# A logarithm's constant as an immediate, and the softmax's 1e-9 as an eighth tap, in a convolution with a rational feed-forward layer

## The edit

ScalarE's Ln takes its bias as a number in the instruction, and the tensor one_eps goes with its memset and its semaphore. The buffer taps gets eight columns for a head in place of seven. The eighth is set to 1e-9 once, at the start, in both buffers; the softmax's sum then runs over all eight, which adds 1e-9, and the addition (L639 in the tiles, L527 at the start) is taken out, with its semaphore. Every other access to the taps takes the first seven of each eight. The raw taps keep their seven columns.

```diff
+    SLOTS = TAPS + 1
-        one_eps = sb("one_eps", [P, 1])
-        taps = [sb(f"taps{n}", [P, TAPW]) for n in range(2)]
+        taps = [sb(f"taps{n}", [P, NH * SLOTS]) for n in range(2)]
+        def raw_heads(buf):
+            return buf[:, :].rearrange("p (n k) -> p n k", k=TAPS)
+
+        def with_eps(buf):
+            return buf[:, :].rearrange("p (n k) -> p n k", k=SLOTS)
+
         def per_head(buf):
-            return buf[:, :].rearrange("p (n k) -> p n k", k=TAPS)
+            return with_eps(buf)[:, :, 0:TAPS]
...
             def tap_exp(buf, done):
-                act.activation(buf[:, :], buf[:, :], ACT.Exp).then_inc(done, 1)
+                act.activation(per_head(buf), per_head(buf), ACT.Exp).then_inc(done, 1)
...
-            act.wait_ge(eps_ready, 1)
...
-                act.activation(slot(den, g), slot(den, g), ACT.Ln, bias=one_eps[:, 0:1]).then_inc(ln_ready, 1)
+                act.activation(slot(den, g), slot(den, g), ACT.Ln, bias=1.0 + 1e-6).then_inc(ln_ready, 1)
...
-            dve.memset(one_eps[:, :], 1.0 + 1e-6).then_inc(eps_ready, 1)
+            for n in range(2):
+                dve.memset(with_eps(taps[n])[:, :, TAPS:SLOTS], 1e-9).then_inc(tap_eps, 1)
...
             def pre_softmax_end(s, parity):
 
+                dve.wait_ge(tap_eps, 2)
                 dve.wait_ge(pre_exp, s + 1)
-                dve.tensor_reduce(out=tap_sum[parity][:, :], in_=per_head(taps[parity]), op=ALU.add,
+                dve.tensor_reduce(out=tap_sum[parity][:, :], in_=with_eps(taps[parity]), op=ALU.add,
                                   axis=AX.X).then_inc(pre_sum, 1)
                 dve.wait_ge(pre_sum, s + 1)
-                dve.tensor_scalar(tap_sum[parity][:, :], tap_sum[parity][:, :], 1e-9, None,
-                                  ALU.add).then_inc(pre_eps, 1)
-                dve.wait_ge(pre_eps, s + 1)
...
                     if taps_ahead and q == 4:
                         dve.wait_ge(exp_ready, t + 1)
-                        dve.tensor_reduce(out=tap_sum[1 - odd][:, :], in_=per_head(taps[1 - odd]), op=ALU.add,
+                        dve.tensor_reduce(out=tap_sum[1 - odd][:, :], in_=with_eps(taps[1 - odd]), op=ALU.add,
                                           axis=AX.X).then_inc(sum_ready, 1)
                         dve.wait_ge(sum_ready, t + 1)
-                        dve.tensor_scalar(tap_sum[1 - odd][:, :], tap_sum[1 - odd][:, :], 1e-9, None, ALU.add).then_inc(eps_added, 1)
-                        dve.wait_ge(eps_added, t + 1)
```

More of the change, by code:

```diff
@@ L157, in conv_rational_ffn @@
         wi_lo_ready = sem("wi_lo_ready")
-        eps_ready = sem("eps_ready")
         pre_max = sem("pre_max")
         pre_sum = sem("pre_sum")
-        pre_eps = sem("pre_eps")
+        tap_eps = sem("tap_eps")
         pre_inv = sem("pre_inv")
@@ L169, in conv_rational_ffn @@
         sum_ready = sem("sum_ready")
-        eps_added = sem("eps_added")
         inv_ready = sem("inv_ready")
@@ L377, in tile @@
                         pool.wait_ge(max_ready, t + 1)
-                        pool.tensor_tensor(per_head(taps[1 - odd]), per_head(taps_raw[1 - odd]),
+                        pool.tensor_tensor(per_head(taps[1 - odd]), raw_heads(taps_raw[1 - odd]),
                                            over_taps(tap_max[1 - odd]), ALU.subtract).then_inc(sub_ready, 1)
@@ L509, in _ @@
             dve.memset(xwin[1][:, 0:(HALO - TOK) * D], 0.0).then_inc(halo_zero, 1)
-            dve.memset(one_eps[:, :], 1.0 + 1e-6).then_inc(eps_ready, 1)
+            for n in range(2):
+                dve.memset(with_eps(taps[n])[:, :, TAPS:SLOTS], 1e-9).then_inc(tap_eps, 1)
             def pre_softmax_start(s, parity):
                 dve.wait_ge(taps_loaded[parity], after_dmas(s, parity))
-                dve.tensor_reduce(out=tap_max[parity][:, :], in_=per_head(taps_raw[parity]), op=ALU.max,
+                dve.tensor_reduce(out=tap_max[parity][:, :], in_=raw_heads(taps_raw[parity]), op=ALU.max,
                                   axis=AX.X).then_inc(pre_max, 1)
                 dve.wait_ge(pre_max, s + 1)
-                dve.tensor_tensor(per_head(taps[parity]), per_head(taps_raw[parity]), over_taps(tap_max[parity]),
+                dve.tensor_tensor(per_head(taps[parity]), raw_heads(taps_raw[parity]), over_taps(tap_max[parity]),
                                   ALU.subtract).then_inc(pre_sub, 1)
             def pre_softmax_end(s, parity):
+                dve.wait_ge(tap_eps, 2)
                 dve.wait_ge(pre_exp, s + 1)
-                dve.tensor_reduce(out=tap_sum[parity][:, :], in_=per_head(taps[parity]), op=ALU.add,
+                dve.tensor_reduce(out=tap_sum[parity][:, :], in_=with_eps(taps[parity]), op=ALU.add,
                                   axis=AX.X).then_inc(pre_sum, 1)
                 dve.wait_ge(pre_sum, s + 1)
-                dve.tensor_scalar(tap_sum[parity][:, :], tap_sum[parity][:, :], 1e-9, None,
-                                  ALU.add).then_inc(pre_eps, 1)
-                dve.wait_ge(pre_eps, s + 1)
                 dve.reciprocal(tap_inv[parity][:, :], tap_sum[parity][:, :]).then_inc(pre_inv, 1)
@@ L631, in tile @@
                         dve.wait_ge(taps_loaded[1 - odd], after_dmas(t + 3, 1 - odd))
-                        dve.tensor_reduce(out=tap_max[1 - odd][:, :], in_=per_head(taps_raw[1 - odd]), op=ALU.max,
+                        dve.tensor_reduce(out=tap_max[1 - odd][:, :], in_=raw_heads(taps_raw[1 - odd]), op=ALU.max,
                                           axis=AX.X).then_inc(max_ready, 1)
```

## The program it belongs to

```python
w = weight_gen - np.max(weight_gen, axis=-1, keepdims=True)
w = np.exp(w)
w = w / (np.sum(w, axis=-1, keepdims=True) + 1e-09)
out = np.einsum('bshk,bskhg->bshg', w, x_unf)        # 7 taps, 8 heads of 24 channels

h = x @ w_in
P = a[0] + a[1] * h + a[2] * h**2 + a[3] * h**3
Q = 1.0 + np.abs(b[0]) * np.abs(h) + np.abs(b[1]) * h**2
g = P / (Q + 1e-06)
return (g @ w_out).astype(np.float32)
```

## Where the time went without the edit

| what | value |
|---|---|
| time, median of 3 runs | 1422.62 us (1420.06 to 1422.70) |
| profiled execution: its own time | 1420.86 us |
| its span | 1419.1 us, 19150 instructions |
| PE busy | 1307.0 us (92%) |
| ACT busy | 1270.7 us (90%), 1030 instructions |
| DVE busy | 1214.8 us (86%), 872 instructions |
| POOL busy | 1036.6 us (73%), 672 instructions |
| DMA | 107 GB/s in the mean |

### Profiler output for the unedited kernel

The page is one execution under the profiler, slowest core; times in us unless marked ns, Lnnn a source line. Parts: engine busy times, 40 slices in busy tenths (PEclk is TensorE's granted clock), DMA queues, the critical chain, the costliest instruction groups (busy, mean ns, idle before and its releaser), DMA issues.

```text
span 1419.1 us, 19150 instructions
## 1 busy us (share of the span) xinstructions
PE 1307.0 (92%) x6912; PEld 1178.2 (83%) x6912; DVE 1214.8 (86%) x872; ACT 1270.7 (90%) x1030; POOL 1036.6 (73%) x672
## 2 busy tenths in 40 slices
PE   0279999999999999999999999999999999999997
PEld 0268898888898888889888888988888888888897
DVE  2988898899889889989888998988988898898775
ACT  1278999999999999999999999999999999999995
POOL 1878787787878778878777887877788787787210
PEclk9889999999999999999999999999999999999999
DMA  2534444534544544454454354445345445533432
GB/s 89 144 90 110 103 117 114 128 85 107 131 94 114 125 117 88 115 120 105 109 131 107 87 126 108 117 109 131 87 102 131 97 117 120 119 83 81 100 68 67
DMA packets 35486, 152.21 MB, mean 107 GB/s; under 512 B 3992, under 2 KB 10260, under 8 KB 35472
## 3 DMA queue, kind: packets, MB, share of 16 engines
q0 software_dynamic: 18432, 100.67, 34.9%
q1 hardware_dynamic: 16752, 51.36, 10.5%
q10 hardware_dynamic: 288, 0.00, 0.0%
HBM read 38.78 MB, written 12.58 MB: 36 GB/s over the span
## 4 chain that ended last, share of the span: by engine, by line
PE 62%; ACT 25%; issue 7%; DVE 4%; DMA 2%; SPq 0%; ACTq 0%; DVEq 0%
PE ops L690 33%; PE hps L680 28%; ACT num L479 7%; ACT beta L474 6%; ACT den L452 6%; ACT den L471 4%; DMA xwin<-in_x 2%; ACT out_sb L446 2%; PE hps L665 1%; DVE gate L543 1%; DVE conv L554 1%; ACT den L455 1%; DVE gate L605 0%; DVE wi_lo L561 0%; DVE num L621 0%
## 5 line engine op out<-in xcount | busy, mean ns | idle before, releaser
L690 PE MATMUL ops<-wo,gate 128*128 128x192 f32 x4096 | 702.2, 327 | 41.7 <-ACT out_sb L446 35.8
L690 PEld LDWEIGHTS ops<-wo,gate 128*128 128x128 f32 x4096 | 676.0, 191 | 69.8 <-issue 48.5
L621 DVE TENSOR_TENSOR num<-num,hps 128x1536 f32<-128x1536 f32 (+1 forms) x192 | 301.6, 1571 | 153.4 <-ACT num L479 153.4
L327 POOL TENSOR_TENSOR conv<-conv,prod 128x768 f32<-128x768 f32 (+2 forms) x192 | 395.2, 2058 | 15.0
L605 DVE SCALAR_TENSOR_TENSOR gate<-num,coef,den 128x1536 f32<-128x1536 f32 (+1 forms) x192 | 375.0, 1953 | 2.6 <-issue 1.6
L323 POOL TENSOR_TENSOR prod<-xwin,taps 128x768 f32<-128x768 f32 (+2 forms) x192 | 336.7, 1754 | 3.4
L624 DVE SCALAR_TENSOR_TENSOR num<-num,coef,hps 128x1536 f32<-128x1536 f32 (+1 forms) x192 | 314.2, 1637 | 6.8
L346 POOL DMA_DIRECT2D den<-beta x128 | 112.7, 881 | 265.8 <-ACT beta L474 260.3
L479 ACT ACTIVATE num<-hps,coef 128x1536 f32<-128x1536 f32 (+1 forms) x192 | 287.8, 1499 | 0.0
L452 ACT ACTIVATE den<-den,one_eps 128x1536 f32<-128x1536 f32 (+1 forms) x192 | 277.8, 1447 | 0.0
L471 ACT ACTIVATE den<-hps,absb 128x1536 f32<-128x1536 f32 x128 | 196.6, 1536 | 77.1 <-PE hps L680 70.5
(11 more groups left out here) (52 smaller groups left out, 766.5 us busy)
## 6 DMA issues: line engine op xcount, KB each, us to landing
den<-beta POOLq DMA_DIRECT2D x128, 768.0 KB, 5.6
xwin<-in_x SPq DMA_DIRECT2D x30, 960.0 KB
out<-out_sb SPq DMA_DIRECT2D x32, 384.0 KB, 3.8
taps_raw<-in_weight_gen SPq DMA_DIRECT2D x32, 112.0 KB, 3.9
wo<-in_moe_w_out SPq DMA_DIRECT2D x1, 1536.0 KB, 13.6
num<-in_moe_w_in SPq DMA_DIRECT2D x2, 512.0 KB, 6.6
num<-in_moe_w_in SPq DMA_DIRECT2D x4, 256.0 KB, 7.9
xwin<-in_x SPq DMA_DIRECT2D x1, 768.0 KB
```

Source lines behind the costliest of these rows:

```text
L327: pool.tensor_tensor(conv[parity][:, cols], conv[parity][:, cols], prod[k % 2][:, cols], ALU.add).then_inc(conv_steps, 1)
L621: dve.tensor_tensor(slot(num, g), slot(num, g), h_of(q), ALU.mult).then_inc(num2_ready, 1)
L690: last = pe.matmul(ops[:, j // 2, (j % 2) * D:(j % 2 + 1) * D], gate[:, g % GATE_RING, n * COLS + j * P:n * COLS + (j + 1) * P], wo[:, c, ...
```

## Measured

Change in run time: -0.51%.

| | before | changed |
|---|---|---|
| time, median of 5 runs | 1421.82 us (1420.00 to 1422.70) | 1414.12 us (1413.42 to 1414.97) |
| profiled execution: its own time, its span | 1420.86, 1419.1 us | 1414.09, 1412.3 us |
| busy: PE, ACT, DVE, POOL | 1307.0, 1270.7, 1214.8, 1036.6 us | 1307.0, 1253.8, 1201.9, 1040.7 us |
| start of the first evacuation of ops | 134.80 us | 132.28 us |
| mean distance of the next 29 | 41.683 us | 41.531 us |

The ratio is 0.9949, with a 95% interval of 0.9935 to 0.9964: the change saves 0.5%, 7 to 8 us. The forecast was 1413.5 us. The last three rows of the table split the gain, since every tile has one evacuation: the start gives 2.5 us, the steady tiles 29 x 0.152 = 4.4 us, and the end takes 0.2 us back. That is 6.8 us between the two profiled executions; the medians differ by 7.7 us.

A forecast was written before the change was run, and what follows sets the result against it. Bound: ACT's serial stretch of about 13.7 us plus PE's of about 28 us per tile. Terms -5.9 - 2.6 = -8.5 us gave 1412.4 or 1414.1 us by starting point; forecast 1413.5 us, range 1409.5 to 1418.5.

The forecast's parts named there:

- Part 1: Ln's constant as an immediate: 0.09 us for each of two Ln per tile on ACT's chain, together -5.9 us.
- the 0.3 us for three further Ln at the two ends: At the start and behind the last tile, about three more Ln are serial and save 0.3 us.
- Part 2: Steady tiles: removing L639's 29 additions, some 40 us of DVE, gains 0 us, since L621 waits for ACT anyway.
- 1.6 to 2.6 us as its sign: Steady tiles: DVE's wait before the L621 behind the removed L639 grows from 1.24 to between 1.6 and 2.6 us.
- Part 3: First tiles, where DVE is on the chain: removing L639 and L527 gives 2.2 and 0.4 us, sum -2.6 us.
- the step "PE can use the 2.2 us that it waited for that gate": First tiles: without L639 gate L605 ends 2.7 us sooner, of which PE gains its 2.2 us wait; ends 0 and 2.2.
- The 0.4 us for L527: At 53.90 us, removing L527, which waits 0.77 us for POOL, saves 0.4 us; ends 0 and 0.77.
- Part 4: Added work (longer sum, two memsets, padded view): 0 in steady tiles, 0.05 us once at the start; bad end 5.4 us.
- Rival 3: Exp of the taps (L410) slowed by 32 short runs, 0.64 us longer per tile: 1431 to 1433 us; chance 0.06.
- The first one: First tiles: port order falls otherwise, gate still waits, only ACT's -5.9 us shows: 1415.0 to 1416.7 us; chance 0.20.
- The second: Ln on the chain: the immediate brings nothing, only the first tiles' -2.6 us is left: 1418.3 to 1420.0 us; chance 0.12.

The follow-up runs named there:

- the eight pointers: Changed kernel with numbers in place of eight pointers per tile in L474, L477 and L482 at q = 2 and 3 (another function): 1391.24 us, ratio 0.9787.

## Afterwards

### Why the prediction was right

**Part 1, the immediate: right in its mechanism, with the size a little high.** The prediction took 0.09 us for a pointer on the chain, and the eight pointers give 0.091. It counted two Ln per tile; the extra pointer on six instructions of a tile, which cost 0.07 us in all, shows that the place decides. Measured were 0.15 us per tile in the changed kernel and 0.17 with the immediate alone, where 0.18 had been forecast: 4.4 to 5.0 us in place of 5.6. In the changed kernel some 0.03 us per tile are lost; their place I have not found. Of the 0.3 us for three further Ln at the two ends, about 0.1 us shows: the end took 0.16 us more, but its last 64 products alone took 0.28 us more. Of the two readings of the Trainium skill (ScalarE: Activation LUTs, What ACT_TABLE_LOAD costs) that the prediction set against each other, the runs bear out the one in which a pointer's 93 ns come on top and are not covered by the neighbours' overlap: 88 ns shorter Ln, 91 ns per pointer on the chain.

**Part 2, no gain from 29 additions in the steady tiles: right**, and shown by the kernel without them, at 0.9997. The way there was not quite the one forecast: the prediction let the 1.4 us go into the wait for L479, and gave 1.6 to 2.6 us as its sign. That wait grew to 1.58 us only, since 0.94 of the 1.4 us went into the gate's wait for POOL, which the prediction had seen in the first tile and left out here. Taking instructions off DVE brought nothing where DVE waits for another engine anyway.

**Part 3, the first tiles: right that the addition makes the gate lose its turn; two terms are mis-sized, and the sum was met by luck.** The gate stood ready, took its turn when POOL's product ended and lasted 2.39 us; one addition less, in the first tile of the kernel before, gives 2.2 us by itself. But the step "PE can use the 2.2 us that it waited for that gate" left out what follows a wait: the granted clock. PE's 2.2 us and 1.75 us of slower products, less 0.7 us of waiting for POOL, make 3.3 us by PE's rows and 3.2 by the distance to the first evacuation. The 0.4 us for L527 were too much. With the eighth column alone DVE gets from its first product of x to its first L627 in 68.14 - 30.87 = 37.27 us, where the kernel before takes 68.47 - 30.94 = 37.53: 0.26 us. Behind it PE's next 15 products took 5.19 in place of 4.39 us at a granted clock of 0.65 in place of 0.76 (72 to 78.5 us), and the 0.26 us were gone. In the changed kernel there is no such gain at all (69.25 - 31.61 = 37.64 us), and x was there 0.67 us later than in the profiled execution of the kernel before. So the start's 2.5 us are 3.2 less 0.7 us for a later load, and the 2.6 us forecast were 2.2 and 0.4.

**Part 4, what is added: right.** L414 takes 393 ns against L410's 387. Rival 3 falls with that: the 32 runs of seven cost ACT at most 6 ns together. POOL's multiplies into prod take 1788 ns at 768 columns, before 1792. One thing on POOL did get longer and was not named: the scaling of the taps, from 575 to 634 ns (632 with the eighth column alone, 578 with the immediate alone); it is not on the chain.

**The total.** The sum was -8.5 us; the profiled executions differ by 6.8, the medians by 7.7. The forecast of 1413.5 us lies 0.6 us from the measured 1414.12 partly because it was set midway between two starting points 1.8 us apart.

**The rivals.** The first one's condition, that the gate might still lose its turn, did not come true in the changed kernel, with or without the addition. The second is out by the immediate alone.

### What to carry to other kernels

Ask of an instruction not how often it runs but where it stands between the two ends of the stretch that another engine waits for: six pointers more per tile cost 0.07 us, less than one pointer's 0.09, and moving a single instruction of 0.7 us ahead of one that PE did not wait for gave 28 us, over three times what this change gives. In this kernel a [128,1] operand that holds a constant was worth replacing by a number on ACT's critical stretch, and nowhere else. Time saved on an engine that waits at the port shared with POOL can go to the next instruction that needs the port: here 0.94 of 1.4 us did.

### What the runs showed of the hardware

- A wait of PE can cost twice. In the first tile PE stood still for 2.2 us, and the granted clock was then 0.72 from 104 to 108 us and 0.80 from 108 to 111; the 24 products behind the wait took 5.81 in place of 4.06 us.
- The clock makes this kernel's end uncertain: 64 identical products took 10.68, 12.08, 12.36 and 13.60 us in four profiled executions, and the shortest went with a granted clock of 1.00 throughout, the longest with 0.71 and 0.61 in two stretches of 5 us. The wait of 3.51 us ahead of them was the same in both.
- An addition over 32 elements on DVE took 1.08 to 1.39 us in the tiles, where POOL was at work, and 0.18 us in two of its three places at the start; the reciprocal of the same 32 elements took 0.35 us every time, and the sum over taps 0.37. In the rows the addition lasts until POOL's instruction ends (L639 to 101.50, L323 to 101.46), the other two don't. The Trainium skill (SBUF — State Buffer, Who interferes with whom) says that a tensor_scalar can enter a mode that takes the port pair shared with POOL, that whoever has the pair keeps it for the whole instruction, and that on this chip a tensor_reduce never contends; the rows agree with all three.
- Which engine got the port next turned on a few tenths of a microsecond: a gate that started 0.49 us or more before POOL's sum went first, one 0.39 us or less before it went second. POOL's DMA issue was running or starting in between, and whether it or the start of the sum counts is open.
